# Moving GpSimd's multiply of the next step's a in front of its keys, in a WKV recurrence kernel with an MoE-style tail

## The chip, the cores and the metric

The kernel runs on one core of one Trainium2 chip. The metric is the device time of one execution in microseconds (us). Engines: PE is TensorE, DVE is VectorE, ACT is ScalarE, POOL is GpSimd, SP is SyncE, which here only issues transfers.

## What is computed

Two stages follow each other. The first is a recurrence with a state matrix for each of 32 heads (4 batches, 8 heads, 768 steps of time, 40 dimensions):

```
y[t]  = r[t] @ state
Sa    = state @ a[t]
state = state * w[t] - outer(Sa, b[t]) + outer(v[t], k[t])
```

The second takes y as x (4 x 768 x 320) through `relu(x @ w_in)`, a convolution of three taps along the sequence, `h * sigmoid(conv) @ w_out`, a two-dimensional discrete Fourier transform whose real part is added, a normalisation of each row, and `u + relu(un @ w_ch1) @ w_ch2`. Only the first stage is touched by the change.

## The kernel before

**Tiling.** The 768 steps of time are cut into 6 steps of the kernel (`STEPS`) of two chunks of 64 (`C`). Inside a chunk the recurrence is solved in matrix form. For one step of the kernel: `scan` (DVE, line 483 to 488) makes the running products of the decays w, `after` from the chunk's end and `decay` from its begin; `at` (POOL, line 418) multiplies a with `decay`, in place, in two instructions, one per chunk; `keys` (POOL, line 428) multiplies k and b with `after`, in place, in two instructions for each of four blocks of heads. From these `gram` (PE, line 718) makes the products of a with b and of a with k, eight in all: four with b (`gram:*:1:*`), which ACT copies out (lines 625 to 631), four with k, which DVE copies out with a mask (line 519). `split` and 31 `sub` (DVE, lines 524 to 533) solve a triangular system by rows; `unsplit` (DVE, lines 540 and 545) turns the result back; `mj`, `mt` (PE, lines 735 and 744) and `diag` (POOL line 452 and ACT line 608) put the inverse together; `pu` (PE, line 755) applies it. Then for each chunk the state is carried: `sat`, `sa` (PE), `xn` (PE line 789, added on DVE line 558, multiplied on POOL line 441), and the outputs `st` and `y` (PE lines 782, 802, 804; DVE lines 550 and 565).

**Order.** Every engine has its own queue, and all are written out from one list by hand: `START`, then the table `STEP` once for each g from 0 to 4, then `LAST`. A word such as `at:2:0:0` in `STEP` means "a of step g+2", so the inverse of a step is prepared while the two steps ahead of it are at work. An engine takes the words that concern it in the list's order. Words that stand for step 6 or later fall out, so `at:2:0:0` and the four `keys:2:0:*` are there for g = 0 to 3. The four keys of a step are numbered anew in the list's order: whichever word comes first is block 0.

**PSUM.** Products go to six banks in turn. The bank of a job is fixed by its place in the list; PE waits for the drain of the bank's last owner before it writes.

**Tables.** The weights of the second stage are split into a high and a low part by POOL during the first (`fetch` SP line 347, `halve` POOL lines 432 and 434, `put` SP lines 353 and 355), in pieces of 998 columns through the buffer `w_in`, which the decays w of each step use too (SP line 291). Three pieces go by in a `STEP`, `halve:0`, `halve:1` and `halve:2`.

**What POOL waits for.** For `at`: the transfer of a (SP line 300) and all four decays of its step. For a block of `keys`: its transfer (SP line 309) and its `after`. Waits in the code of PE for a `gram`:

```
pe.wait_ge(s_at, 2 * (g + 1))
pe.wait_ge(s_bt if c else s_kt, NB * g + 2 * (b // 2) + 2)
```

so the first product wants both halves of `at` and the keys of blocks 0 and 1. ACT, before it copies the first product out, resets `inv` from `eye` (line 578), which waits for DVE's line 545.

Of the kernel before, what the change touches and what calls it, by code (L numbers as in the profile page):

```python
# [58 lines left out]
akv:1:0:0:0 akv:1:0:0 st:0:0:1:0 st:0:0:1 sa:0:0:3 tb:1:1:2 akv:1:0:1:0 akv:1:0:1 scan:2:0:2 st:0:0:2:0 xn:0:0:0  # L59
st:0:0:2 st:0:0:3:0 akv:1:0:2:0 akv:1:0:2 st:0:0:3 akv:1:0:3:0 scan:2:0:3 sub:1 scan:2:0:1 sa:0:0:2 tb:1:1:1 tb:1:1:0  # L60
fetch:0 akv:1:0:3 xn:0:0:2 xn:0:0:1 xn:0:0:3 y:0:0:0:0 y:0:0:0 y:0:0:1:0 y:0:0:1 sub:1 tb:1:0:0 tb:1:0:1 y:0:0:2:0
y:0:0:2 xt:0:0:1 tb:1:0:3 sub:1 halve:0 sat:0:1:1 sub:1 sub:1 put:0 sub:1 sub:1 keys:2:0:2 sat:0:1:0 sub:1 y:0:0:3:0
y:0:0:3 chunk:1:0:0 xt:0:0:0 sa:0:1:0 sa:0:1:1 sa:0:1:3 st:0:1:1:0 keys:2:0:0 xn:0:1:0 st:0:1:1 sub:1 tb:1:0:2
sa:0:1:2 st:0:1:0:0 st:0:1:3:0 keys:2:0:1 at:2:0:0 sub:1 st:0:1:0 st:0:1:2:0 st:0:1:2 keys:2:0:3 st:0:1:3 sub:1
halve:1 fetch:1 xn:0:1:1 sub:1 xn:0:1:2 xn:0:1:3 y:0:1:0:0 put:1 y:0:1:1:0 ends:2:0:0 y:0:1:2:0 y:0:1:1 y:0:1:0
gram:2:1:0:0 sub:1 fetch:2 sub:1 sub:1 gram:2:1:1:0 unsplit:1:0:0 halve:2 y:0:1:2 eye:2:0:0 gram:2:0:0:0 y:0:1:3:0
gram:2:1:0 gram:2:1:1 gram:2:0:0 y:0:1:3 gram:2:1:2:0 gram:2:1:3:0 gram:2:1:3 gram:2:1:2 gram:2:0:1:0 gram:2:0:1
# [1608 lines left out]
```

## Time and profile before

| | us |
|---|---|
| median of 3 runs (lowest, highest) | 951.8 (948.87, 952.12) |
| the profiled execution's own time | 951.02 |
| span of its trace | 949.2 |
| busy: PE, DVE, ACT, POOL | 859.1, 597.1, 423.5, 178.7 |
| first stage in the trace | 0 to about 470 |
| mean granted TensorE clock over the span | 0.951 of full |

The difference of 1.8 us between the profiled execution's time and its span lies outside the trace. A busy share is over the whole span; the change sits in four short stretches of it, near 120, 195, 268 and 340 us, which is where the rows below come from. A row of a timeline has the start in us, the time from the start of the first to the end of the last instruction merged in it, the engine, the line, the operation with its tiles, the count, and in brackets how long the engine had been idle and what ended that.

### The profile page before, as it was taken

The page shows a single profiled execution, that of the slowest core. Times are in us where ns is not written, and L with a number is a line of the kernel's source. Part 1 is how long each engine was busy: PE and PEld are TensorE (multiplying, and loading weights), DVE is VectorE, ACT ScalarE, POOL GpSimd, SP SyncE. Part 2 cuts the span into 40 slices and gives each one's busy share as a digit, 9 for nine tenths or more (in the row PEclk, how much of TensorE's full clock was granted, in tenths as well). Part 3 has the DMA queues.
Part 4 walks back from the last instruction along what each step waited for, and adds up shares of the span by engine and source line. Part 5 has one row for each costly group of instructions (what it writes and reads, how often), then busy time and mean ns, then how long its engine had stood idle before and what let it go on. Part 6 is the DMA issues. An engine that isn't in the chain of part 4 may idle for free.

```text
span 949.2 us, 26324 instructions
## 1 busy us (share of the span) xinstructions
PE 859.1 (91%) x11113; PEld 819.9 (86%) x11113; DVE 597.1 (63%) x1183; ACT 423.5 (45%) x816; POOL 178.7 (19%) x195
## 2 busy tenths in 40 slices
PE   1759988988988989989789899999999999999998
PEld 1659878878988888988789799999999999999998
DVE  8896866865776776371467655757377574775622
ACT  1565346337438438434165344632456324652311
POOL 5260272282192191231000000000000000000000
PEclk9878997997998997998999999999999999999999
DMA  9751572572573682354790010000100020000000
GB/s 315 212 182 47 169 233 100 185 255 84 194 269 109 191 275 60 92 159 138 265 379 1 1 50 22 1 1 18 54 21 1 1 65 7 21 1 2 21 21 21
DMA packets 58677, 100.79 MB, mean 106 GB/s; under 512 B 28529, under 2 KB 40562, under 8 KB 54898
## 3 DMA queue, kind: packets, MB, share of 16 engines
q1 hardware_dynamic: 58562, 99.11, 31.5%
q8 instruction: 90, 1.47, 0.7%
q14 instruction: 25, 0.20, 0.1%
HBM read 76.40 MB, written 22.70 MB: 104 GB/s over the span
## 4 chain that ended last, share of the span: by engine, by line
PE 40%; DVE 8%; ACT 1%; issue 1%; DVEq 0%; ACTq 0%
PE psum L1376 18%; PE psum L1436 9%; PE psum L1402 9%; PE psum L1456 2%; DVE stats L1245 1%; PE psum L1472 1%; DVE res L1255 1%; DVE hid L1191 1%; DVE cv L1268 1%; DVE res L1236 1%; DVE cv L1266 1%; DVE tok L1247 1%; DVE xn L1180 1%; DVE res L1237 1%; DVE gs L1186 0%
## 5 line engine op out<-in xcount | busy, mean ns | idle before, releaser
L1376 PE MATMUL psum<-xn,w 128*128 128x384 f32 x640 | 125.2, 339 | 0.2 <-DVE xn L1180 0.2
L1376 PEld LDWEIGHTS psum<-xn,w 128*128 128x128 f32 x640 | 110.5, 188 | 1.1 <-issue 0.6
L1376 PE MATMUL psum<-xs,w 128*128 128x384 f32 x512 | 97.1, 342 | 7.1 <-PEq L1587 5.3
L1376 PEld LDWEIGHTS psum<-xs,w 128*128 128x128 f32 x512 | 91.4, 193 | 7.5 <-issue 7.5
L1402 PE MATMUL psum<-w,gs 128*128 128x320 f32 x576 | 91.2, 314 | 5.3 <-DVE gs L1186 5.3
L1402 PEld LDWEIGHTS psum<-w,gs 128*128 128x128 f32 x576 | 87.7, 191 | 6.8 <-DVE gs L1186 6.8
L718 PE MATMUL bank<-at,kb 64*64 64x64 f32 x1536 | 54.4, 248 | 38.7 <-DVE kb L502 21.3
L718 PEld LDWEIGHTS bank<-at,kb 64*64 64x64 f32 x1536 | 50.0, 158 | 41.9 <-issue 37.7
L441 POOL TENSOR_TENSOR xi<-xi,w_end 40x320 f32<-40x320 f32 x44 | 30.9, 721 | 204.6 <-issue 149.4
L533 DVE TENSOR_TENSOR inv<-inv,outer 128x31 f32<-128x31 f32 (+15 forms) x186 | 64.9, 349 | 6.4
L531 DVE TENSOR_TENSOR outer<-low,inv 128x31 f32<-128x31 f32 (+15 forms) x186 | 62.4, 335 | 5.0
L550 DVE TENSOR_TENSOR score<-bank,mask 128x512 f32<-128x512 f32 x48 | 32.7, 690 | 51.4 <-PE bank L782 50.8
L1266 DVE SCALAR_TENSOR_TENSOR cv<-hp,conv,cv 128x768 f32<-128x768 f32 x32 | 32.6, 1018 | 51.3 <-ACT cv L1077 51.3
L755 PE MATMUL bank<-inv_t,rhs 128*80 128x128 f32 x384 | 57.5, 318 | 5.3 <-ACT inv_t L658 3.1
L1436 PE MATMUL psum<-w,hid 128*128 128x320 f32 x360 | 59.9, 311 | 2.3 <-DVE res L1255 1.2
L1436 PE MATMUL psum<-w,gs 128*128 128x320 f32 x360 | 60.0, 311 | 0.0
L1436 PEld LDWEIGHTS psum<-w,hid 128*128 128x128 f32 x360 | 54.9, 188 | 4.6 <-DVE hid L1191 2.8
L755 PEld LDWEIGHTS bank<-inv_t,rhs 128*80 128x80 f32 x384 | 53.1, 180 | 6.5 <-issue 6.0
L1436 PEld LDWEIGHTS psum<-w,gs 128*128 128x128 f32 x360 | 55.4, 188 | 1.2 <-DVE gs L1191 1.0
L428 POOL TENSOR_TENSOR kb<-kb,after 128x512 f32<-128x512 f32 x44 | 52.9, 1229 | 18.4 <-DMA kb<-in_kb 18.2
L1191 DVE SCALAR_TENSOR_TENSOR gs<-psum,gs 128x384 fp32r<-128x384 f32 x40 | 22.3, 557 | 52.0 <-ACT gs L1056 52.0
L782 PE MATMUL bank<-rt,zt 128*128 128x128 f32 x384 | 53.7, 284 | 0.6 <-DVE y_t L565 0.6
(128 smaller groups left out, 1669.6 us busy)
## 6 DMA issues: line engine op xcount, KB each, us to landing
kb<-in_kb SPq DMA_DIRECT2D x24, 512.0 KB, 8.4
rt<-in_rt SPq DMA_DIRECT2D x12, 1024.0 KB, 8.1
w_in<-in_tables SPq DMA_DIRECT2D x13, 499.0 KB, 3.6
high_scratch<-w_in SPq DMA_DIRECT2D x13, 499.0 KB, 3.1
low_scratch<-w_in SPq DMA_DIRECT2D x13, 499.0 KB, 4.2
at<-in_a SPq DMA_DIRECT2D x6, 1024.0 KB, 4.9
zt<-in_vt SPq DMA_DIRECT2D x12, 512.0 KB, 9.4
w_in<-in_w SPq DMA_DIRECT2D x18, 260.0 KB, 4.3
```

Source lines behind the costliest of these rows:

```text
L428: nc.gpsimd.tensor_tensor(x, x, by, ALU.mult).then_inc(done, 1)
L531: link(nc.vector.tensor_tensor(prod, low[:, b + 1:Q, b:b + 1].broadcast_to([128, n, m]), inv[:, b:b + 1, 0:m].broadcast_to([128, n, m]), A ...
L533: link(nc.vector.tensor_tensor(inv[:, b + 1:Q, 0:m], inv[:, b + 1:Q, 0:m], prod, ALU.add))
L550: nc.vector.tensor_tensor(score[:, b * NH:(b + 1) * NH, :], bank, mask[:, :].unsqueeze(1).broadcast_to([128, NH, C]), ALU.mult).then_inc(d ...
L718: last = mm(out[C * cc:C * cc + C, i, :], kb[r, n, cc, c, :], at_chunks[r, n, cc, :], start=True, stop=True)
L755: last = mm(t[0:2 * D, 128 * i:128 * i + 128], rhs[:, h, :], inv_t[:, h, :, :], start=True, stop=True)
L782: last = mm(t[:, 128 * i:128 * i + 128], zt[:, c, n, :], rt[:, c, n, :, :], start=True, stop=True)
L1191: nc.vector.scalar_tensor_tensor(hid[q % 2][:, f % 2, 1, :], ps[6 + f % 2][:, 0:HALF], 0.0, f32(hid[q % 2][:, f % 2, 0, :]), ALU.max, ALU. ...
L1266: link(nc.vector.scalar_tensor_tensor(cv[:, :], h[:, 1:S + 1], conv[:, f, 1:2], cv[:, :], ALU.mult, ALU.add))
L1376: last = mm(ps[bank][:, 0:HALF], a[:, 128 * f:128 * f + 128], y[:, HALF * half:HALF * (half + 1)], start=(i == 0), stop=(i == len(every) - 1))
L1402: last = mm(ps[t][:, 0:DM], gs[:, f % 2, x, 128 * t:128 * t + 128], w2[:, y, f, :], start=(f == 0 and m == 0), stop=(f == NF - 1 and m == 2))
L1436: last = mm(ps[HALVES[k]][:, 0:DM], hid[h][:, f % 2, x, 128 * k:128 * k + 128], w4[:, y, f, :], start=(f == 0 and m == 0), stop=(f == NC - ...
```

## The change

The word `at:2:0:0` of the table `STEP` moves from behind `keys:2:0:1` to behind `put:0`. Nothing else changes; the other lines of the diff are words that moved over a line's end.

```diff
-y:0:0:2 xt:0:0:1 tb:1:0:3 sub:1 halve:0 sat:0:1:1 sub:1 sub:1 put:0 sub:1 sub:1 keys:2:0:2 sat:0:1:0 sub:1 y:0:0:3:0
+y:0:0:2 xt:0:0:1 tb:1:0:3 sub:1 halve:0 sat:0:1:1 sub:1 sub:1 put:0 at:2:0:0 sub:1 sub:1 keys:2:0:2 sat:0:1:0 sub:1
...
-sa:0:1:2 st:0:1:0:0 st:0:1:3:0 keys:2:0:1 at:2:0:0 sub:1 st:0:1:0 st:0:1:2:0 st:0:1:2 keys:2:0:3 st:0:1:3 sub:1
+tb:1:0:2 sa:0:1:2 st:0:1:0:0 st:0:1:3:0 keys:2:0:1 sub:1 st:0:1:0 st:0:1:2:0 st:0:1:2 keys:2:0:3 st:0:1:3 sub:1
```

POOL's queue in one pass of `STEP`, before, from the first table piece to the second (the names are those of the section on the kernel; each block of keys is two rows, k and b):

```order
L434 TENSOR_TENSOR w_in<-w_in 128x998 [waits s_phigh]
L428 TENSOR_TENSOR kb<-kb,after 128x8x64 [waits s_after,s_kb0]
L428 TENSOR_TENSOR kb<-kb,after 128x8x64 [waits s_after,s_kb1]
L441 TENSOR_TENSOR xi<-xi,w_end 40x8x40 [waits s_end,drained0]
L428 TENSOR_TENSOR kb<-kb,after 128x8x64 [waits s_after,s_kb2]
L418 TENSOR_TENSOR at<-at,decay 128x16x64 [waits s_decay,s_a]
L418 TENSOR_TENSOR at<-at,decay 128x16x64
L428 TENSOR_TENSOR kb<-kb,after 128x8x64 [waits s_after,s_kb3]
L432 CAST w_in<-w_in 128x998 [waits s_fetch]
```

The same place with the change:

```order
L434 TENSOR_TENSOR w_in<-w_in 128x998 [waits s_phigh]
L418 TENSOR_TENSOR at<-at,decay 128x16x64 [waits s_decay,s_a]
L418 TENSOR_TENSOR at<-at,decay 128x16x64
L428 TENSOR_TENSOR kb<-kb,after 128x8x64 [waits s_after,s_kb0]
L428 TENSOR_TENSOR kb<-kb,after 128x8x64 [waits s_after,s_kb1]
L441 TENSOR_TENSOR xi<-xi,w_end 40x8x40 [waits s_end,drained0]
L428 TENSOR_TENSOR kb<-kb,after 128x8x64 [waits s_after,s_kb2]
L428 TENSOR_TENSOR kb<-kb,after 128x8x64 [waits s_after,s_kb3]
L432 CAST w_in<-w_in 128x998 [waits s_fetch]
```

The two instructions of `at` now stand ahead of all eight of the keys and ahead of the state's multiply (line 441). The queues of PE, DVE, ACT and SP are the same in both. What stands on PE at the place that waits for `at` is this, in both kernels: the first three Gram products, the last quarter of y's product (lines 802 and 804), and the next two products:

```order
L718 MATMUL bank3<-at,kb 64x64 [waits s_kt,s_at]
L718 MATMUL bank3<-at,kb 64x64 x7
L802 MATMUL bank4<-rt,x_t 40x64 [waits drained2,drained0]
L802 MATMUL bank4<-rt,x_t 40x64
L804 MATMUL bank4<-score,kb_tok 40x64 x2
L718 MATMUL bank0<-at,kb 64x64 [waits s_bt,s_at,drained0]
L718 MATMUL bank5<-at,kb 64x64 [waits s_bt,s_at,drained5]
```

Banks 0 and 5 here were last written by y's products, which DVE drains in line 565.

## Rows read from the trace of the kernel before

**Rows 1.** The page: the 40 slices of the span, PE busy and TensorE's clock, in tenths.
```profile
PE   1759988988988989989789899999999999999998
...
PEclk9878997997998997998999999999999999999999
```

**Rows 2.** Timeline of POOL, 183 to 210 us (g = 1).
```profile
187.37 1.95 POOL L434 TENSOR_TENSOR w_in<-w_in 128x998 fp32r<-128x998 f32 x1
192.05 4.60 POOL L428 TENSOR_TENSOR kb<-kb,after 128x512 f32<-128x512 f32 x4 [2.73 <-DMA kb<-in_kb]
196.60 0.72 POOL L441 TENSOR_TENSOR xi<-xi,w_end 40x320 f32<-40x320 f32 x1
...
199.57 4.33 POOL L418 TENSOR_TENSOR at<-at,decay 128x1024 f32<-128x1024 f32 x2
203.87 2.31 POOL L428 TENSOR_TENSOR kb<-kb,after 128x512 f32<-128x512 f32 x2
```

**Rows 3.** Timeline of PE: its first Gram product behind a wait, g = 0 to 3.
```profile
130.11 0.98 PE L718 MATMUL bank<-at,kb 64*64 64x64 f32 x32 [2.60 <-issue]
204.00 1.55 PE L718 MATMUL bank<-at,kb 64*64 64x64 f32 x32 [2.69 <-issue]
277.71 0.97 PE L718 MATMUL bank<-at,kb 64*64 64x64 f32 x32 [1.89 <-issue]
347.89 0.98 PE L718 MATMUL bank<-at,kb 64*64 64x64 f32 x32 [0.86 <-issue]
```

**Rows 4.** Timeline of ACT: first copies of Gram products, and its next idle time.
```profile
134.25 0.37 ACT L625 ACTIVATE gram_b<-bank 32x256 f32<-32x256 f32 x1
207.06 1.02 ACT L578 COPY inv<-eye 128x1024 f32<-128x1024 f32 x1 [11.75 <-DVE inv_d L545]
209.00 0.37 ACT L625 ACTIVATE gram_b<-bank 32x256 f32<-32x256 f32 x1 [0.93 <-PE bank L718]
...
223.32 1.16 ACT L658 COPY inv_t<-bank 32x512 f32<-32x512 f32 x2 [2.45 <-PE bank L744]
```

**Rows 5.** Timeline: DVE's third product of y (g = 1), PE's wait at g = 3.
```profile
206.82 0.40 DVE L565 TENSOR_TENSOR y_t<-bank,y_t 128x256 f32<-128x256 f32 x1
353.04 1.74 PE L718 MATMUL bank<-at,kb 64*64 64x64 f32 x64 [0.62 <-DVE y_t L565]
```

**Rows 6.** Stretches of PE around its wait: length, PE busy (x), granted clock, DMA share, GB/s.
```profile
201.30:204.00 2.70, 0.01 (x2) 1.00 0.79 288
204.00:208.50 4.50, 4.50 (x87) 0.62 0.15 58
277.70:282.20 4.50, 4.49 (x144) 1.00 0.16 57
```

**Rows 7.** Timeline of SP (transfer of a), the list of transfers, and POOL at g = 3.
```profile
178.67 0.34 SPq L300 DMA_DIRECT2D at<-in_a  x1
at<-in_a SPq DMA_DIRECT2D x6, 1024.0 KB, 4.9
348.42 2.33 POOL L428 TENSOR_TENSOR kb<-kb,after 128x512 f32<-128x512 f32 x2 [0.63 <-DMA kb<-in_kb]
```

**Rows 8.** Timeline of DVE, 190 to 195 us, without and beside POOL.
```profile
190.20 0.35 DVE L531 TENSOR_TENSOR outer<-low,inv 128x192 f32<-128x192 f32 x1
194.20 0.33 DVE L531 TENSOR_TENSOR outer<-low,inv 128x175 f32<-128x175 f32 x1
```

**Rows 9.** Timeline of PE at full and at half clock: lines 718, 735 and 755.
```profile
218.96 2.46 PE L718 MATMUL bank<-at,kb 64*64 64x64 f32 x48 [1.56 <-issue]
356.82 3.16 PE L735 MATMUL bank<-inner,gram_m 32*32 32x32 f32 x128
214.84 1.96 PE L735 MATMUL bank<-inner,gram_m 32*32 32x32 f32 x111 [1.72 <-issue]
366.92 3.67 PE L755 MATMUL bank<-inv_t,rhs 128*80 128x128 f32 x16 [1.20 <-ACT inv_t L658]
372.14 2.85 PE L755 MATMUL bank<-inv_t,rhs 128*80 128x128 f32 x24
```

More of the change, by code:

```diff
@@ L61 @@
 fetch:0 akv:1:0:3 xn:0:0:2 xn:0:0:1 xn:0:0:3 y:0:0:0:0 y:0:0:0 y:0:0:1:0 y:0:0:1 sub:1 tb:1:0:0 tb:1:0:1 y:0:0:2:0
-y:0:0:2 xt:0:0:1 tb:1:0:3 sub:1 halve:0 sat:0:1:1 sub:1 sub:1 put:0 sub:1 sub:1 keys:2:0:2 sat:0:1:0 sub:1 y:0:0:3:0
-y:0:0:3 chunk:1:0:0 xt:0:0:0 sa:0:1:0 sa:0:1:1 sa:0:1:3 st:0:1:1:0 keys:2:0:0 xn:0:1:0 st:0:1:1 sub:1 tb:1:0:2
-sa:0:1:2 st:0:1:0:0 st:0:1:3:0 keys:2:0:1 at:2:0:0 sub:1 st:0:1:0 st:0:1:2:0 st:0:1:2 keys:2:0:3 st:0:1:3 sub:1
+y:0:0:2 xt:0:0:1 tb:1:0:3 sub:1 halve:0 sat:0:1:1 sub:1 sub:1 put:0 at:2:0:0 sub:1 sub:1 keys:2:0:2 sat:0:1:0 sub:1
+y:0:0:3:0 y:0:0:3 chunk:1:0:0 xt:0:0:0 sa:0:1:0 sa:0:1:1 sa:0:1:3 st:0:1:1:0 keys:2:0:0 xn:0:1:0 st:0:1:1 sub:1
+tb:1:0:2 sa:0:1:2 st:0:1:0:0 st:0:1:3:0 keys:2:0:1 sub:1 st:0:1:0 st:0:1:2:0 st:0:1:2 keys:2:0:3 st:0:1:3 sub:1
 halve:1 fetch:1 xn:0:1:1 sub:1 xn:0:1:2 xn:0:1:3 y:0:1:0:0 put:1 y:0:1:1:0 ends:2:0:0 y:0:1:2:0 y:0:1:1 y:0:1:0
```

## The prediction

> **What bounds the kernel now.** I read the page first. Its slices [rows 1] show PE nine to ten tenths busy from the middle on, with the clock at full. That is the second stage, which the change does not touch. In the first stage, the left half, PE is at seven to nine tenths and its clock falls again and again, so engines hand work to each other and no one of them sets the pace throughout. The change can act only there, and only in four places, g = 0 to 3.
>
> Next I read POOL's timeline at one of these places, g = 1 [rows 2]. The split of the first table piece ends at 189.32 (187.37 + 1.95), then POOL idles 2.73 us for the transfer of the keys, multiplies blocks 0 and 1, one block of the state, block 2, and then a in 4.33 us, which ends at 203.90. PE's first Gram product starts at 204.00, 0.10 later, after 2.69 us of idle time [rows 3]. The view calls that idle time "issue", but its end is at the end of `at`, and it is so each time: a wait of 2.60, 2.69, 1.89 and 0.86 us. The stretch of 2.70 us holds no matmul to speak of [rows 6]. So `at` is the releaser of this wait; the keys of blocks 0 and 1 were ready long before (196.65 at g = 1).
>
> The third view says whether anybody needs PE there. ACT copies the products out, and before that it resets `inv`, for which it waits on DVE's turned-back inverse [rows 4]. At g = 0 its first copy (134.25) follows the reset with no idle time; at g = 2 and 3 the timeline shows the same. Only at g = 1 does it idle 0.93 us for PE. So **DVE and ACT, not PE, carry the chain over this place** in three of four passes.
>
> **The change part by part.**
>
> *The wait of PE.* With the change POOL starts `at` behind the first table piece. At g = 1 that is 189.32, so `at` ends at 193.65, blocks 0 and 1 at 198.25 (four instructions, 4.60 us), and PE, which comes to this point at 201.3 (204.00 less 2.69), finds all it wants 3.0 us early. The whole wait goes: 2.60 + 2.69 + 1.89 + 0.86 = 8.04 us of idle PE time over the four passes.
>
> *What of it counts.* PE then runs ahead of its partners, but not far. Behind the wait stand three half products, the last parts of y and the rest of the three products, 4.5 us of work without a pause [rows 6], and then a product whose bank was last drained by DVE's third y multiplication. That one stands in DVE's queue behind the turned-back inverse, which does not move, and ends at 207.22 [rows 5]. PE would be there at 201.3 + 4.5 = 205.8 and idle 1.4 us. At g = 3 it already does so now: it idled 0.62 us for this very drain. The idle time is moved, not taken away. What is left is ACT's 0.93 us at g = 1: its first copy can start at 208.08, when the reset is done, and not at 209.00. **Gain: 0.93 + 0 + 0 + 0 = 0.9 us.** A bound from below for it is nothing: later in the pass ACT idles 2.45 us for PE [rows 4], and PE's products ahead of that came out of an idle time of 1.56 us that no engine explains [rows 9], which may not move with ACT. From above it is the whole 8.04 us. I take 0.93, since ACT's copies run without a gap from 209.00 to about 220.9 and the order in which PE and ACT release each other is unchanged.
>
> *Why at g = 1 and not elsewhere.* There the clock was granted at half, 1.2 GHz in place of 2.4, for much of the stretch behind the wait, mean 0.62; the same work (4.5 us at full clock from 277.70) had 144 matmuls done at g = 2 where at g = 1 only 87 were [rows 6]. That fall came behind 2.7 us of idle PE. With the wait gone it should not come at this point, which is how the 0.93 us is won.
>
> *The keys and what POOL does behind them.* Blocks 0 and 1 end 1.6 us later than before (198.25 for 196.65), 3.0 us before they are wanted. The state's multiply (line 441) also is 1.65 us later; its next reader on PE, the transpose of the state, stands in the queue behind `mj`, which runs at 214.84 [rows 9], over 16 us later, so it costs nothing. Block 3 and all behind it could be earlier by the idle 2.73 us that `at` fills, but block 3 has a transfer of its own that lands late: at g = 3 POOL idled 0.63 us for it [rows 7]. So the second table piece starts as before, or up to half a microsecond sooner. Price nothing, both ways.
>
> *The transfer of a.* `at` now waits at POOL's head of the line with eight key instructions queued behind it. SP issues a at 178.67 and such a transfer takes 4.9 us in the median [rows 7], so it is there at 183.6, 5.7 us before 189.32. The decays are older still. Price nothing; if it landed more than 5.7 + 3.0 us late, PE would wait again.
>
> *DVE beside POOL.* Between 189.3 and 192.0 POOL was idle and is now busy. DVE's multiplication of 192 columns took 0.35 us without POOL and that of 175 columns 0.33 us with POOL beside it [rows 8]; in proportion to the columns no delay is seen. Price nothing. By that rule the move would put a holder twice as long beside DVE's substitutions; this trace does not agree with it at 194.20 us.
>
> **Sum.** 951.02 - 0.93 = 950.09 for the profiled execution. That one was 0.78 under the median of the three, so set against the median the forecast is 951.8 - 0.9 = **950.9 us**.
>
> **The rivals.**
>
> *All of PE's wait comes back.* If PE were the chain in the first stage, 8.04 us would: 951.8 - 8.0 = 943.8. For it speaks that each wait ends with `at`; against it ACT's missing idle time at g = 0, 2 and 3. Chance 0.05.
>
> *The clock stays up.* The substitute for the long idle time is a shorter one, and the half clock over `pu` might go too. There 16 matmuls took 3.67 us at half clock, while 24 took 2.85 at full, so 16 would take 1.90 [rows 9]: 1.77 us a pass, 7.1 in four, and 951.8 - 0.9 - 7.1 = 943.8 as well. Against it: `pu` lies more than 10 us behind this place, with idle times of its own ahead of it. Chance 0.05.
>
> *Slower: the moved idle time brings the clock down over the products that ACT waits for.* PE now idles just ahead of the next products and of `mj`. Whichever falls at half clock is dearer: 48 matmuls of line 718 took 2.46 us at half clock, where 64 took 1.74 at full [rows 5, 9], so 64 would cost 3.3, or 1.5 more; `mj` took 3.16 for its 128 at mostly half clock against 1.96 for 111, or 2.26 for 128, so 0.9 more. Together 2.4 us a pass. It decides once PE ends `mj` later than ACT ends its fourth product; at g = 1 `mj` ended at 216.80 and ACT, four products of five copies of about 0.37 us each behind 209.00, at 216.4, so most of it, some 2 us, would count: 951.8 - 0.9 + 4 x 2 = 958.9. Against it: at g = 0 and 2 longer idle times did not bring the clock down. Chance 0.06.
>
> *Slower: the port.* If `at` held DVE up once for its whole 2.17 us in each pass, where DVE's y product at 191 is what PE's next one waits for: 951.8 - 0.9 + 4 x 2.17 = 959.6. Rows 8 speak against it. The rule of the skill named above is this rival. Chance 0.03.
>
> *Nothing at all*, because `at` or a key block waits in its new place for a transfer, or because the 0.93 us is lost again in the idle times that follow: 951.8. This lies inside "the same". Chance 0.2, beside 0.61 for the forecast.
>
> **How the numbers follow.** A measurement of this kernel can tell about 0.5%, 4.8 us, from no change. Forecast and "nothing" both lie within it: 0.81. Faster by more takes the first two rivals, 0.10; slower by more the two others, 0.09. The range has to hold 8 in 10: it takes in the forecast and "nothing" (950.9 to 951.8), and the clock's share, since a half clock over one or two passes' `pu` comes or goes at 1.77 us each: from 950.9 - 2 x 1.77 = 947.4 to 951.8 + 1.77 = 953.6. The rivals on both sides are left out.
>
> **What the changed profile would show.** PE's first Gram product at each of the four places starts straight behind y, at 201.3 and not 204.0 at g = 1, and its clock stays at full there. A new idle time of 0.9 to 1.5 us on PE, ended by DVE's line 565, stands 4.5 us later. ACT's first copy follows the reset of `inv` without idle time in all four. POOL's `at` is 4.3 us long with no wait ahead of it. The forecast is wrong if ACT's first copies come earlier by more than 0.93 us against the passes' start, or if the time between two passes moves by over 1 us at g = 0, 2 or 3.

## The result and the profile after

| | before | with the change |
|---|---|---|
| median of the paired runs, us (lowest, highest; runs) | 951.72 (945.29, 955.87; 20) | 946.76 (943.20, 954.62; 20) |
| ratio of the two, 95% interval | | 0.9962 (0.9944 to 0.9981) |
| profiled execution, span of its trace, us | 951.02, 949.2 | 944.68, 942.9 |
| mean granted TensorE clock of that execution | 0.951 | 0.958 |

The kernel became faster by 0.38%, 3.6 us, with an interval from 1.8 to 5.3 us. That is less than the 0.5% that was taken as the bound of what can be told, so it falls under "the same", but with 20 runs a side the interval leaves no change out. The two medians lie further apart, 5.0 us; the means, 951.1 and 947.6, differ by 3.4. Later the changed kernel ran 12 times more and the kernel before was run again beside every experiment. All of it together, 115 runs of before with a mean of 950.3 us and 32 of the change with a mean of 948.1, gives **2.2 us gained, give or take 1.2** (twice the standard error); executions over 1.5% above the fastest of their kernel are left out of all means here and below, and with those of before, six of them, it is 2.6. The forecast gain was 0.9 us. The forecast's 951.8 us times the ratio is 948.2, inside the range; the median of 946.76 itself lies 0.6 us under its low end, 947.4.

The timeline of POOL at g = 1 with the change answers to [rows 2]:

```profile
185.58 1.95 POOL L434 TENSOR_TENSOR w_in<-w_in 128x998 fp32r<-128x998 f32 x1
187.49 4.33 POOL L418 TENSOR_TENSOR at<-at,decay 128x1024 f32<-128x1024 f32 x2
191.78 4.60 POOL L428 TENSOR_TENSOR kb<-kb,after 128x512 f32<-128x512 f32 x4
196.33 0.73 POOL L441 TENSOR_TENSOR xi<-xi,w_end 40x320 f32<-40x320 f32 x1
197.02 2.34 POOL L428 TENSOR_TENSOR kb<-kb,after 128x512 f32<-128x512 f32 x2
200.11 2.33 POOL L428 TENSOR_TENSOR kb<-kb,after 128x512 f32<-128x512 f32 x2 [0.76 <-DMA kb<-in_kb]
```

`at` runs straight behind the table piece, in the time in which POOL used to wait for the keys' transfer. The two first blocks of keys end at 196.38, ahead of PE, and the last one now waits for its transfer, by 0.76 us here and by 1.90, 2.35 and 2.31 us at g = 0, 2 and 3.

PE's timeline, first Gram products of g = 0, 1 and 2 with the change, for [rows 3, 5]:

```profile
128.07 0.98 PE L718 MATMUL bank<-at,kb 64*64 64x64 f32 x32
...
131.89 0.44 PE L718 MATMUL bank<-at,kb 64*64 64x64 f32 x6 [1.78 <-issue]
...
198.61 0.45 PE L718 MATMUL bank<-at,kb 64*64 64x64 f32 x8
...
204.71 1.74 PE L718 MATMUL bank<-at,kb 64*64 64x64 f32 x64 [0.94 <-DVE y_t L565]
...
269.80 0.98 PE L718 MATMUL bank<-at,kb 64*64 64x64 f32 x32
```

The first products begin with no bracket behind them: the wait for `at` is gone. At g = 1 the clock is at full behind them, where it was 0.62 before (length, PE busy, granted clock, DMA share, GB/s):

```profile
198.60:203.10 4.50, 4.33 (x135) 1.00 0.31 125
```

A shorter idle time has come up behind them. At g = 1 (0.94 us) and g = 3 (0.85) it is ended by DVE's line 565, as the prediction said, and it begins 5.2 us behind the first product. At g = 0 and 2 it is another one: PE stops for 1.78 and 1.62 us in the middle of a product, only 2.0 and 3.0 us behind the first, and the view knows no releaser for it. The last section comes back to these stops.

ACT's timeline with the change, for [rows 4]:

```profile
204.49 1.02 ACT L578 COPY inv<-eye 128x1024 f32<-128x1024 f32 x1 [11.80 <-DVE inv_d L545]
205.44 0.37 ACT L625 ACTIVATE gram_b<-bank 32x256 f32<-32x256 f32 x1
...
217.35 1.17 ACT L658 COPY inv_t<-bank 32x512 f32<-32x512 f32 x2
```

Here are two idle times that are gone, the 0.93 us ahead of line 625 and the 2.45 us ahead of line 658. The queues of ACT are the same in both kernels, so the start of every instruction can be set against its start before. The changed kernel is 0.4 us late at 99 us, before the change can act, and 0.6 at 118. At the first `pu` behind g = 0 it is level, at the end of that `pu` 2.63 us ahead, at 205.44 it is 3.56 ahead (0.9 more, as forecast), at 217.35 5.97 ahead (2.4 more), and it enters the second stage 5.2 us ahead. So of these 5.2 us the forecast names 0.93. The largest part, 2.6 us, lies in `pu` of g = 0. This is PE's timeline there, before:

```profile
153.43 4.43 PE L755 MATMUL bank<-inv_t,rhs 128*80 128x128 f32 x24
```

and with the change:

```profile
152.39 2.85 PE L755 MATMUL bank<-inv_t,rhs 128*80 128x128 f32 x24
```

The same 24 matmuls took 4.43 us and 2.85. The clock's columns (length, PE busy, granted clock, DMA share, GB/s) say why. Before:

```profile
146.00:158.00 12.00, 11.70 (x156) 0.57 0.12 46
```

and with the change:

```profile
146.00:158.00 12.00, 10.21 (x137) 0.86 0.08 31
```

At g = 2 it is the other way round, and the lead shrinks from 6.6 us to 4.7. With the change:

```profile
294.25 4.45 PE L755 MATMUL bank<-inv_t,rhs 128*80 128x128 f32 x24
```

and before:

```profile
300.55 2.85 PE L755 MATMUL bank<-inv_t,rhs 128*80 128x128 f32 x24
```

One trace a side can't tell whether the change did any of this, or the 2.45 us. The experiments had to.

### The profile page after: what moved, and what is told of

The parts are those of the page before. It is cut to its first block, busy times and chain, and to the rows that moved or that the text cites. A ratio compares the mean times of both kernels' runs of the same rounds, so it can differ in the third digit from the quotient of the medians.

```text
span 942.9 us, 26324 instructions
## 1 busy us (share of the span) xinstructions
PE 854.0 (91%) x11113; PEld 813.8 (86%) x11113; DVE 597.1 (63%) x1183; ACT 423.8 (45%) x816; POOL 179.4 (19%) x195
## 4 chain that ended last, share of the span: by engine, by line
PE 40%; DVE 9%; ACT 1%; issue 1%; DVEq 0%; ACTq 0%
PE psum L1376 18%; PE psum L1436 9%; PE psum L1402 8%; PE psum L1456 2%; DVE stats L1245 1%; PE psum L1472 1%; DVE res L1255 1%; DVE hid L1191 1%; DVE cv L1268 1%; DVE res L1236 1%; DVE cv L1266 1%; DVE tok L1247 1%; DVE xn L1180 1%; DVE gs L1186 1%; DVE res L1237 1%
## 5 line engine op out<-in xcount | busy, mean ns | idle before, releaser
L718 PE MATMUL bank<-at,kb 64*64 64x64 f32 x1536 | 51.9, 236 | 37.7 <-DVE kb L502 21.2
L718 PEld LDWEIGHTS bank<-at,kb 64*64 64x64 f32 x1536 | 46.8, 147 | 41.6 <-issue 34.5
```

The lines of the kernel that those rows point to most:

```text
L718: last = mm(out[C * cc:C * cc + C, i, :], kb[r, n, cc, c, :], at_chunks[r, n, cc, :], start=True, stop=True)
```

## The experiments

Four theories stood. **A**: a wait of PE costs only what ACT idles for it. **B**: idle PE brings the clock down, and that costs. **C**: PE comes late to the dense products behind the wait. **D** came up with the traces: the table pieces on POOL bound the pass through its copy of the diagonal blocks (line 452). All kernels were run beside the kernel before.

### The kernel before, a second time

No edit.

> The kernel before, once more, for a second trace of it. All theories: ratio 1.000. What it tells is how much of the difference between the two traces is the scatter of one execution. Theory A (one idle time of 0.93 us, the rest chance): PE's four waits for at are again 2.6, 2.7, 1.9 and 0.9 us within 0.3, ACT's first copy waits for PE in one pass or none, and the time from one reset of inv to the next spreads over 3 us in no order. Theory B (the wait brings TensorE's clock down): in at least two of the four passes the granted clock is at half within 10 us behind the wait. Theory C (PE comes late to the dense products behind it): in at least two of the four passes ACT idles over 0.5 us for PE at line 625 or for line 744.

Measured: ratio 0.9977 (0.9943 to 1.0011), 949.1 us, span of the trace 944.7, which is 4.5 us less than the first trace of the same program. PE's waits for `at` were 0.41, 1.40, 1.42 and 0.77 us, 4.0 in place of 8.0. ACT idled for PE in no pass by more than 0.1 us ahead of its first copy (line 625) or of the first pair of copies of line 658. POOL's row at g = 1 shows where the waits went:

```profile
189.58 4.59 POOL L428 TENSOR_TENSOR kb<-kb,after 128x512 f32<-128x512 f32 x4 [1.27 <-DMA kb<-in_kb]
```

The keys' transfer kept POOL for 1.27 us, where it was 2.73 in the first trace [rows 2], and `at` ended that much sooner behind the first table piece. It is so in every pass: POOL waited 3.39, 2.73, 2.07 and 1.00 us for the keys in the first trace and 0.77, 1.27, 1.50 and 0.86 in this one, and PE's waits went with it. So the length of PE's wait follows from when the keys land, and that differs from execution to execution. The clock was not so different: the same 24 matmuls of `pu` at g = 0 took 4.47 us here too, with the clock at 0.60 from 146 to 158.

No theory came through whole. A had the same four waits again, within 0.3 us, and three of them were shorter by 0.5 to 2.2. B wanted half clock within 10 us behind the wait in two passes of four; the clock was at full there in all four. C wanted ACT to idle over 0.5 us for PE at one of the two lines in two passes; ahead of the first copies it did in none. The second pair of copies of line 658 does not tell the kernels apart: it waited 0.56 to 1.28 us for line 744 in every pass of both, before and changed.

### The change, a second time

No edit of the changed kernel.

> The change once more. Ratio 0.996 within its interval, as measured. Theory A: the pass times are those of the kernel before less 0.9 us in one pass. Theory B: the half clock between the first Gram product and the end of pu is shorter by 3 us or more over the four passes. Theory C: ACT idles less than 0.3 us for PE at lines 625 and 744 in all four passes.

Measured: 948.43 us, ratio 0.9982 (0.9952 to 1.0013). ACT idled under 0.1 us ahead of the first copies at both lines in all four passes, as C had it. From the first Gram product of each of the four passes to the end of its `pu`, TensorE was granted half clock for 27 us in all here and for 31 in the first trace of the change, against 44 and 34 in the two of before, as B had it; in the 12 us of `pu` at g = 0 the clock was 0.72, between 0.60 and 0.86. The two kernels alone, 12 runs each, differ by 0.4 us in the mean here; it takes all of the runs to see the 2.2.

### `at` between the second block of keys and the state's multiply

```diff
-y:0:0:3 chunk:1:0:0 xt:0:0:0 sa:0:1:0 sa:0:1:1 sa:0:1:3 st:0:1:1:0 keys:2:0:0 xn:0:1:0 st:0:1:1 sub:1 tb:1:0:2
+y:0:0:3 chunk:1:0:0 xt:0:0:0 sa:0:1:0 sa:0:1:1 sa:0:1:3 st:0:1:1:0 keys:2:0:0 at:2:0:0 xn:0:1:0 st:0:1:1 sub:1 tb:1:0:2
-sa:0:1:2 st:0:1:0:0 st:0:1:3:0 keys:2:0:1 at:2:0:0 sub:1 st:0:1:0 st:0:1:2:0 st:0:1:2 keys:2:0:3 st:0:1:3 sub:1
+sa:0:1:2 st:0:1:0:0 st:0:1:3:0 keys:2:0:1 sub:1 st:0:1:0 st:0:1:2:0 st:0:1:2 keys:2:0:3 st:0:1:3 sub:1
```

> at stands behind blocks 0 and 1 of the keys and ahead of the state's multiply. By the rows of before it ends at 201.0 at g = 1, just ahead of PE's arrival at 201.3, and PE's whole wait goes in every pass, while blocks 0 and 1 are ready as early as before. All theories in which PE's wait is the cause (A, B and C): same ratio as the change, 0.996. A theory by which the change wins through something else on POOL's queue (the place of the keys or of the first table piece): nearer 1.000.

Measured: 947.76 us, ratio 0.9969 (0.9938 to 1.0001). PE had no wait for `at` in any pass. It gains what the change gains, within the interval, as it should if it is the wait that counts and not the place in front of the keys. But the interval also just holds no gain at all, so this run alone doesn't decide it.

### `at` behind all keys

```diff
-sa:0:1:2 st:0:1:0:0 st:0:1:3:0 keys:2:0:1 at:2:0:0 sub:1 st:0:1:0 st:0:1:2:0 st:0:1:2 keys:2:0:3 st:0:1:3 sub:1
+sa:0:1:2 st:0:1:0:0 st:0:1:3:0 keys:2:0:1 sub:1 st:0:1:0 st:0:1:2:0 st:0:1:2 keys:2:0:3 at:2:0:0 st:0:1:3 sub:1
```

> at stands behind all four blocks of keys, so it ends some 2.3 us later than before and PE's waits grow by 2.3 us each, to 4.9, 5.0, 4.2 and 3.2 us. Theory A, by the rows of before: the first Gram product is done 2.3 us later, ACT's first copy waits for PE by 1.2 us or more in every pass, so 4 x 1.3 to 4 x 2.3, 5 to 9 us slower (ratio 1.005 to 1.010). Theory B: more than that, since the longer wait brings the clock down in every pass, 1.010 to 1.015. If only chance was at work: 1.000.

Measured: 972.67 us, ratio 1.0242 (1.0196 to 1.0289), so 23 us slower, well over what was expected. POOL, PE and ACT at g = 1:

```profile
210.80 2.33 POOL L428 TENSOR_TENSOR kb<-kb,after 128x512 f32<-128x512 f32 x2 [5.37 <-DMA kb<-in_kb]
213.09 4.32 POOL L418 TENSOR_TENSOR at<-at,decay 128x1024 f32<-128x1024 f32 x2
...
217.50 1.61 PE L718 MATMUL bank<-at,kb 64*64 64x64 f32 x32 [8.48 <-issue]
...
223.17 0.38 ACT L625 ACTIVATE gram_b<-bank 32x256 f32<-32x256 f32 x1 [7.44 <-PE bank L718]
```

The expectation had `at` 2.3 us later and forgot the transfer of the last block, which the prediction itself had read off [rows 7]. `at` now stood behind it, and PE waited 7.9 to 8.7 us in each pass. ACT idled 6.7, 7.4, 7.4 and 6.9 us, 28.5 in all, for 23 us of time. At this length the wait for `at` is on the path in every pass.

### The change, with PE held until the last block of keys

```diff
-                pe.wait_ge(s_bt if c else s_kt, NB * g + 2 * (b // 2) + 2)
+                pe.wait_ge(s_bt if c else s_kt, NB * g + (4 if g > 1 else 2 * (b // 2) + 2))
```

> POOL's order is the change's, but PE waits for all four blocks of keys ahead of every Gram product of steps 2 to 5. In the trace of the change block 3 ends at 131.2, 202.4, 274.1 and 346.8 us, where PE had begun at 128.1, 198.6, 269.8 and 342.1, so PE's waits are 3.1, 3.8, 4.3 and 4.7 us, twice those of the kernel before. Theory A (only what ACT idles counts): the products need 3.1 us, ACT's first copy was ready at 134.9, 205.4, 276.6 and 348.9, so ACT idles 0, 0.1, 0.6 and 1.0 us, together 1.7 us over the change, ratio 0.998 to 1.000. Theory B (idle PE brings the clock down): half clock of 3 to 7 us in the 10 us behind the wait in most passes and 1.5 us a pass on top, so ratio 1.002 to 1.006.

Measured: 959.44 us, ratio 1.0119 (1.0069 to 1.0170), some 9 to 11 us slower than before (by the medians and by the ratio). At g = 1:

```profile
207.36 1.61 PE L718 MATMUL bank<-at,kb 64*64 64x64 f32 x32 [4.08 <-POOL kb L428]
...
213.14 0.37 ACT L625 ACTIVATE gram_b<-bank 32x256 f32<-32x256 f32 x1 [3.11 <-PE bank L718]
```

PE's waits were 3.22, 4.08, 4.45 and 3.31 us, about as expected but for the last, but ACT idled 1.31, 3.11, 3.35 and 1.40, 9.2 in all, where theory A had added up 1.7. The row says what A left out: the first 32 matmuls behind the wait took 1.61 us, not 0.97. The clock was at half there. That is theory B's part; the time lost is far over B's 2 to 6 us too.

### The kernel before, with PE kept busy in its wait

```diff
             elif stage == "gram":
+                if job == first_gram.get(g) and lo == 0:
+                    for _ in range((0, 0, 20, 20, 14, 6)[g]):
+                        mm(t[:, 0:128], ident[:, :], ident[:, :], start=True, stop=True)
                 pe.wait_ge(s_at, 2 * (g + 1))
```

`first_gram` holds each step's first Gram product.

> The kernel before, with PE kept busy in its wait for at: 20, 20, 14 and 6 matmuls of 128 columns on the identity (0.11 us each at full clock, so 2.2, 2.2, 1.5 and 0.7 us) into the bank that the first Gram product overwrites; nothing of the output changes. at ends as before. Theory A: the wait stays, so the time is the kernel before's, 1.000, or up to 1.002 where the added matmuls run past the end of at. Theory B: the clock stays up behind the wait, and the ratio is that of the change, 0.996 to 0.998. Theory C (PE must have begun its products early): 1.000.

Measured: 955.31 us, ratio 1.0042 (1.0012 to 1.0073). The added matmuls were dearer than estimated, 4.73 us for 20 and not 2.2: the trace has two instructions for each, 40 in all, and 0.12 us for one. So they ran on behind the end of `at` and held the products up themselves. At g = 1:

```profile
207.91 4.73 PE L716 MATMUL bank<-ident 128*128 128x128 f32 x40
212.57 0.98 PE L725 MATMUL bank<-at,kb 64*64 64x64 f32 x32
...
215.98 0.37 ACT L625 ACTIVATE gram_b<-bank 32x256 f32<-32x256 f32 x1 [1.16 <-PE bank L725]
```

As a test of the wait alone it failed. Beside the run with PE held, it is the most telling of all. Both hold the first product up by about the same, counted from when PE comes to it, 15.1 us over the four passes (3.22 + 4.08 + 4.45 + 3.31) with PE idle and 14.8 (4.73 + 4.73 + 3.71 + 1.60) with PE busy. Busy, the products behind ran at full clock (0.98 us for 32) and ACT idled 1.19, 1.16, 0.14 and 0 us for the first copy; idle, 9.2. The clock from the start of these products on, first with PE held idle:

```profile
206.00:218.00 12.00, 10.12 (x257) 9.26 (x257) 5.07 (x6) 5.75 (x15) 6.78 (x8) 0.72 0.56 178
```

and with PE kept busy (columns: busy time and count of PE, its weight loads, DVE, ACT and POOL, then the clock, DMA share, GB/s):

```profile
211.00:223.00 12.00, 10.08 (x319) 9.21 (x318) 4.85 (x6) 7.86 (x21) 5.40 (x6) 1.00 0.56 177
```

So **an idle time of PE is dearer than the same delay with PE at work**: some 11 us against 4 over the kernel before, or 13 against 6 over the change, in which PE waits for nothing. The way is the one seen at g = 1 before: the clock falls, the products take 1.65 times as long, and ACT waits for them. ACT's idle times differ by 6.7 us (9.2 less 2.5), the two kernels' mean times by 7.3. One was built on the change and the other on the kernel before, so POOL's order differs too; what holds PE's first product up does not depend on it.

### ACT's reset of `inv` behind two copies

On the kernel before, and the same edit on the change:

```diff
-gram:2:1:0:0 sub:1 fetch:2 sub:1 sub:1 gram:2:1:1:0 unsplit:1:0:0 halve:2 y:0:1:2 eye:2:0:0 gram:2:0:0:0 y:0:1:3:0
-gram:2:1:0 gram:2:1:1 gram:2:0:0 y:0:1:3 gram:2:1:2:0 gram:2:1:3:0 gram:2:1:3 gram:2:1:2 gram:2:0:1:0 gram:2:0:1
+gram:2:1:0:0 sub:1 fetch:2 sub:1 sub:1 gram:2:1:1:0 unsplit:1:0:0 halve:2 y:0:1:2 gram:2:0:0:0 y:0:1:3:0
+gram:2:1:0 gram:2:1:1 eye:2:0:0 gram:2:0:0 y:0:1:3 gram:2:1:2:0 gram:2:1:3:0 gram:2:1:3 gram:2:1:2 gram:2:0:1:0 gram:2:0:1
```

> The kernel before, with ACT's reset of inv moved behind its copies of the first two Gram products. ACT then no longer waits for DVE's turned-back inverse ahead of these copies, and the first product's end on PE, 3.1 us behind at, sets their start: 133.2 in place of 134.25 at g = 0, about 1 us a pass earlier (0 at g = 1). Theory A: 0.5 to 1 us a pass, ratio 0.996 to 0.999. If DVE's chain bounds the pass anyway: 1.000.

> The change, with the same move of the reset of inv. The first product's end on PE is 2.0 to 3.5 us ahead of ACT's old start (202.2 for 205.4 at g = 1), so here the PE time that the change freed reaches ACT. Theory A (the gain was hidden behind DVE's inverse and ACT's reset): 2 to 3 us in each of four passes over the change, ratio to before 0.985 to 0.990, while the same move on the kernel before gives 0.996 to 0.999. If PE's wait for y's drained bank, or the instructions behind, give it back: 0.995 as the change.

Measured: 951.32 us on the kernel before, ratio 1.0013 (0.9981 to 1.0045), and 947.44 on the change, 0.9972 (0.9944 to 1.0000). Neither gained what was expected, 0.996 to 0.999 and 0.985 to 0.990. The freed PE time does reach ACT: with the change its first copy at g = 1 started at 202.64, not 205.44. At g = 1 it was lost again at `pu`:

```profile
213.75 1.02 POOL L432 CAST w_in<-w_in 128x998 fp32r<-128x998 f32 x1 [5.59 <-DMA w_in<-in_tables]
214.85 1.96 POOL L434 TENSOR_TENSOR w_in<-w_in 128x998 fp32r<-128x998 f32 x1
216.74 2.12 POOL L452 COPY inv_t<-inv_d 32x1024 f32<-32x1024 f32 x2
...
219.12 3.67 PE L755 MATMUL bank<-inv_t,rhs 128*80 128x128 f32 x16 [2.55 <-POOL inv_t L452]
```

POOL's copy of the diagonal blocks stands behind the third table piece, which waits 5.59 us for its transfer. It ended at 218.86, and PE waited 2.55 us for it.

### The diagonal copy ahead of the third table piece

On four kernels: before, the change, and both with the reset moved too. `halve:2` moves from behind `unsplit:1:0:0` to behind `diag:1:0:0`:

```diff
-gram:2:1:0:0 sub:1 fetch:2 sub:1 sub:1 gram:2:1:1:0 unsplit:1:0:0 halve:2 y:0:1:2 eye:2:0:0 gram:2:0:0:0 y:0:1:3:0
+gram:2:1:0:0 sub:1 fetch:2 sub:1 sub:1 gram:2:1:1:0 unsplit:1:0:0 y:0:1:2 eye:2:0:0 gram:2:0:0:0 y:0:1:3:0
...
-mj:1:0:0:0 mj:1:0:1:0 mj:1:0:1 mj:1:0:0 gram:2:0:3:0 gram:2:0:2:0 gram:2:0:2 diag:1:0:0 gram:2:0:3 mt:1:0:0:0 mt:1:0:0
+mj:1:0:0:0 mj:1:0:1:0 mj:1:0:1 mj:1:0:0 gram:2:0:3:0 gram:2:0:2:0 gram:2:0:2 diag:1:0:0 halve:2 gram:2:0:3 mt:1:0:0:0 mt:1:0:0
```

> The kernel before, with POOL's copy of the inverse's diagonal blocks (line 452) ahead of the third table piece in place of behind it. In the traces of before and of the change its end and the end of ACT's copy (line 658) lie within 0.3 us of each other in half of the passes, and PE's pu waits for the later one. Theory A (ACT's chain bounds, POOL only ties with it): 1.000, at most 0.5 us a pass better. Theory D (the table pieces bound the pass through this copy, and the change wins by getting them out sooner): 1 us a pass or more, ratio 0.994 to 0.996, as much as the change itself.

> The change, with POOL's copy of the diagonal blocks ahead of the third table piece. Theory A: as the change, 0.996 to 0.998. Theory D: the change has no more to win here, so the same time as the kernel before with the same move.

> The kernel before, with both moves: ACT's reset of inv behind two copies, POOL's diagonal copy ahead of the third table piece. ACT's copies then start when PE has the first product, 3.1 us behind the end of at. About 1 us a pass over before in passes where at ends late, up to 2 where it ends early: ratio 0.991 to 0.997.

> The change with both moves. In the run with the reset alone ACT's copy of line 658 was done 2.7 us earlier at g = 1, and PE then idled 2.55 us for POOL's diagonal copy, which waited for the table piece. With that copy out of the way the freed PE time should reach the end: 2.5 us in each of four passes over the change, so ratio 0.985 to 0.989 to the kernel before, and 4 to 8 us better than both moves without the change. If it is 0.996 again, something else holds pu, and PE's early products are of no worth at all.

Measured, with the runs above for the whole picture (median, us, and ratio to the kernel before with its interval):

| | `at` as before | `at` as in the change |
|---|---|---|
| nothing else | 949.1 to 951.7 | 946.76; 0.9962 (0.9944, 0.9981), and 948.43; 0.9982 (0.9952, 1.0013) |
| reset moved | 951.32; 1.0013 (0.9981, 1.0045) | 947.44; 0.9972 (0.9944, 1.0000) |
| diagonal copy moved | 946.56; 0.9972 (0.9942, 1.0002) | 943.79; 0.9952 (0.9925, 0.9979) |
| both moved | 948.25; 0.9983 (0.9951, 1.0015) | 944.46; 0.9943 (0.9915, 0.9971) |

The change is worth 2.8 to 3.9 us by the medians in each of the three lower rows, where both kernels ran on the same chip side by side. By the means it is 4.8 (give or take 2.8), 3.4 (2.2) and 5.5 us (3.1), so all three are clear of the scatter. If it won through the table pieces (theory D) it would have nothing left in the third row; it gains there too, so D is not its way. The diagonal copy seems to be a bound of its own. Moved, it is worth 3 to 4 us on either side, though on the kernel before its interval just holds no gain, and with the change it makes the best kernels here, 943.8 and 944.5 us, 0.5% under the kernel before. The forecast of 0.985 to 0.989 for both moves on the change was a miss by more than half, and both moves on the kernel before came out at 0.9983 for 0.991 to 0.997. What gives the rest back was not traced. The best single trace, 932.8 us, is one execution, with 34 us at half clock between 90 and 470 us, the least of all here.

## Why the prediction was right, and where it was too small

**The wait of PE** went in all four passes. Right. The idle time that took its place came where it was said at g = 1 and 3, with 0.94 and 0.85 us for the 0.9 to 1.5 forecast, and in the second trace of the change at g = 0, with 1.37. At g = 0 and 2 of the first trace it was a stop inside a product, which the prediction did not have.

**What ACT idled at its first copy.** Right for these two traces: the lead grew by 0.9 us at that copy. But it was taken for a property of the fourth part of the program, and it is an event of an execution. In the second trace of before ACT idled there in no pass; in that of before with the diagonal copy moved it idled 0.83 us at g = 2. That is two passes in twelve.

**The bound from below, "nothing", and the 2.45 us.** The text saw ACT's idle time of 2.45 us ahead of line 658 and set it down as one that "may not move with ACT". Here it failed. Over the same twelve passes with the old place of `at` ACT idled ahead of the first pair of these copies 0.60 and 2.45 us, and less than 0.1 otherwise; in twelve passes of the change, of its second run and of the change with the diagonal copy moved, never more than 0.03. Added up with the first copy, ACT waited for PE 4.8 us longer over three traces of the old place than over three of the new, 1.6 us an execution. **One term that was mis-sized is this one**: the gain by PE's lead on ACT, put at 0.93 for one trace and nothing elsewhere, is some 1.6 us an execution out of six traces, where the whole gain measured is 2.2 (1.0 to 3.4).

**The clock** is the other, put at nothing in the sum and at 0.05 as a rival. The rival "the clock stays up" named the place, `pu`, and its price of 1.77 us for 16 matmuls. In this pair of traces it is the largest part, 2.6 us at g = 0, less what g = 2 gave back. From the first Gram product to the end of `pu` five traces with the old place of `at` have a mean of 9.4 us at half clock a pass, and six with the new place 7.1; single passes, of 3.4 to 17 us and 3.4 to 14, overlap widely.

More executions than were traced can be asked, since each has its mean granted clock on record. The clock is either full or half, so a mean of c over a span of S us is 2 x (1 - c) x S us at half. That gives 86.9 us at half clock for 95 executions of the kernel before and 83.6 for 32 of the change: 3.3 less, give or take 3.1. In the three pairs that ran side by side, reset moved, diagonal copy moved and both, it is 9.0, 4.5 and 10.2 us less with the change. Among executions of one kernel, one with a microsecond more at half clock is 0.31 us longer (227 executions, each against its own kernel's mean). By this estimate the clock stands for some 1.0 of the 2.2 us gained, and in the three pairs for 2.8, 1.4 and 3.1 of 4.8, 3.4 and 5.5. So fewer microseconds at half clock go with the change, and they are about half of what it gains. This is not to be added to the 1.6 us of ACT: the products ahead of both idle times at g = 1 ran in part at half clock [rows 6, 9], so the two overlap, and how they share the gain stays open. What is shown is the way such a cost comes about, by the runs with PE held idle and kept busy: 105.9 us at half clock against 85.0, and 7.3 us of time.

**The range** held, in part by luck. Its low end was set for half clock over `pu` coming and going by chance, which left room for a gain of up to 4.4 us; the measured gain, more than twice the forecast, lies inside by this allowance and not by the sum.

**The signs of being wrong.** The text would be wrong if the time between two passes moved by over 1 us at g = 0, 2 or 3. From one of ACT's resets of `inv` to the next it went from 66.6, 73.8, 74.6 and 71.2 us to 67.3, 70.6, 71.1 and 72.3, so by this sign it was wrong. But the second trace of before has 66.0, 73.3, 71.4 and 71.3: the same program moves by up to 3.2 us, and the sign was finer than the scatter.

**The other rivals.** All 8.04 us coming back: no, as argued from ACT. The moved idle time bringing the clock down over the products ACT waits for: no; behind it 64 matmuls took 1.74 us at g = 1 and 3, as at full clock. The port: the Trainium skill (SBUF — State Buffer, Who interferes with whom) would have DVE's two-input instructions held by `at` in its new place, from 115.16 to 119.49 us at g = 0. No such hold shows. Before, with POOL idle, and with the change, beside `at`, the same instruction of DVE is:

```profile
114.92 0.37 DVE L531 TENSOR_TENSOR outer<-low,inv 128x207 f32<-128x207 f32 x1
```
```profile
115.36 0.37 DVE L531 TENSOR_TENSOR outer<-low,inv 128x207 f32<-128x207 f32 x1
```

DVE's instructions beside `at` start 0.44 us late, just as late as those at 85 us, before the change can act.

**The keys and what POOL does behind them.** Right: the last block waits for its transfer, by 0.76 to 2.35 us in the first trace of the change, and the second table piece gained nothing by it. From the first table piece to the second it is a mean of 18.0 us in the two traces of before and 18.3 in the two of the change. The same late transfer, left out of the expectation for `at` behind all keys, made that one wrong: 23 us for the 5 to 9 of theory A.

## What to carry to other kernels

Read a wait as a distribution, not as a number: here the wait of PE was 8.0 us in one trace and 4.0 in the next of the same program, because a transfer that its releaser queues behind lands differently. An operation whose inputs are early belongs in the idle time ahead of one whose inputs are late; that takes the late transfer out of its chain, and what it gains in one execution depends on how late the transfer would have been. And when an engine's work waits in front of dense matmuls, count the clock with it: a wait of 2.6 us kept ACT waiting for nothing at its first copy at g = 0, while 15 us of waits of 3.2 to 4.5 cost 13 us against the change, and the same delay with PE at work cost 6.

## What was not expected of the hardware

**The clock behind a wait.** In seven waits for `at` or the keys of 3.31 us and more, up to 8.65 us, the first 32 matmuls of line 718 took 1.61 us, as at half clock all through; all seven are of the runs with `at` behind all keys and with PE held. Behind waits of 0.41 to 3.22 us in the five traces with the old place of `at` and the one with PE held, they took 0.97 to 1.12 us, except once 1.55. The length alone doesn't draw the line: the 1.55 came behind 2.69 us, while 2.73, 2.88 and 3.22 us had 0.97 and 0.98, and one wait of 3.35 us, with both moves on the kernel before, had 1.42. What does was not tried.

**PE's stops without a releaser.** The idle times of over half a microsecond inside PE's dense work that the view calls "issue" come close behind the arrival of instructions. The trace lists the packets of 16 KB that bring them. In the four traces of before and of the change there are 36 such stops between 90 and 400 us, those for `at` aside, and each ended 1.2 to 1.7 us after such a packet had landed, while packets are some 4 to 12 us apart and the waits for `at` end anywhere from 0.7 to 5.5 us behind one. The two of the changed kernel at g = 0 and 2 are of them (1.43 and 1.26 us), and so is the stop of 1.56 us that no engine explained in the prediction [rows 9] (1.58 us). They sum up to 10.9 and 11.1 us in the two traces of before and to 10.6 and 9.1 with the change: moved more than taken away. No run was made to test it.
